# ScalarE's order in the first expert block: rounding of the last slice ahead of the negative part of this one

**Profile.** One profiled execution on the slowest core, in us unless ns is written; L12 is line 12 of the kernel. 1 busy time (PEld: TensorE's weight loads), 2 busy tenths in 40 slices (PEclk: granted clock), 3 DMA queues, 4 the chain that ended last, 5 costly groups with the idle time before them and its releaser, 6 DMA issues.

```text
span 953.9 us, 12284 instructions
## 1 busy us (share of the span) xinstructions
PE 937.5 (98%) x4362; PEld 781.6 (82%) x4362; DVE 789.5 (83%) x905; ACT 677.9 (71%) x926; POOL 167.5 (18%) x191
## 2 busy tenths in 40 slices
PE   7989999999999999999999999999999999999998
PEld 7868878888888878888788888888888888888887
DVE  5579998998998998888788788789779888887776
ACT  3569998998998999999655555555546545655554
POOL 3594331332332541033000000000000000000000
PEclk9999999999999999999999999999999999999999
DMA  9700120311112447122210110110011011000101
GB/s 258 220 8 18 50 105 1 111 45 58 54 45 100 144 154 318 68 78 78 78 40 0 45 45 1 34 53 2 1 45 45 1 39 44 1 1 1 45 1 39
DMA packets 14655, 59.02 MB, mean 62 GB/s; under 512 B 3923, under 2 KB 5103, under 8 KB 11009
## 3 DMA queue, kind: packets, MB, share of 16 engines
q1 hardware_dynamic: 10642, 32.27, 10.1%
q0 software_dynamic: 3952, 25.97, 7.3%
HBM read 34.33 MB, written 23.90 MB: 61 GB/s over the span
## 4 chain that ended last, share of the span: by engine, by line
PE 86%; DVE 7%; ACT 3%; issue 3%; DMA 0%; DVEq 0%; SPq 0%; ACTq 0%
PE ACC L752 9%; PE ACC L754 9%; PE ACC L753 9%; PE PQ L665 8%; PE PQ L667 8%; PE PQ L666 8%; PE ACC L707 6%; PE ACC L714 6%; PE ACC L708 6%; PE PQ L565 3%; DVE Gl L1100 3%; DVE G L1077 2%; PE PQ L617 2%; PE PQ L640 2%; PE PQ L639 2%
## 5 line engine op out<-in xcount | busy, mean ns | idle before, releaser
L707 PE MATMUL ACC<-Gh,W 128*128 128x512 f32 x368 | 142.8, 388 | 4.5 <-ACT Gh L870 2.4
L708 PE MATMUL ACC<-Gh,W 128*128 128x512 f32 x368 | 142.0, 386 | 0.0
L1100 DVE SCALAR_TENSOR_TENSOR Gl<-G,Gh 128x1024 fp32r<-128x1024 f32 (+1 forms) x95 | 118.0, 1242 | 23.7 <-ACT Gh L870 23.3
L1102 DVE TENSOR_TENSOR Gl<-G,Gh 128x1024 fp32r<-128x1024 f32 (+1 forms) x94 | 113.0, 1202 | 17.5 <-ACT Gh L872 17.1
L872 ACT ACTIVATE Gh<-G 128x1024 fp32r<-128x1024 f32 (+1 forms) x96 | 100.3, 1045 | 36.1 <-DVE G L1092 30.5
L752 PE MATMUL ACC<-Gh,W 128*128 128x512 f32 (+1 forms) x324 | 124.7, 385 | 0.4 <-DVE Gl L1220 0.4
L754 PE MATMUL ACC<-Gh,W 128*128 128x512 f32 (+1 forms) x324 | 124.5, 384 | 0.0
L753 PE MATMUL ACC<-Gl,W 128*128 128x512 f32 (+1 forms) x324 | 124.5, 384 | 0.0
L1077 DVE SCALAR_TENSOR_TENSOR G<-H,G 128x1024 f32<-128x1024 f32 (+1 forms) x95 | 121.8, 1283 | 0.0
L1092 DVE SCALAR_TENSOR_TENSOR G<-H,G 128x1024 f32<-128x1024 f32 (+1 forms) x95 | 114.5, 1205 | 3.2
L977 ACT ACTIVATE PQ<-PQ 128x512 f32<-128x512 f32 x48 | 27.9, 582 | 111.9 <-PE PQ L667 111.9
(11 more groups left out here) (136 smaller groups left out, 1823.0 us busy)
## 6 DMA issues: line engine op xcount, KB each, us to landing
w_scratch<-stage POOLq DMA_DIRECT2D x4, 1792.0 KB, 7.2
xr<-in_x SPq DMA_DIRECT2D x16, 384.0 KB, 11.3
W3a<-w_scratch POOLq DMA_DIRECT2D x3, 1792.0 KB, 11.0
y_scratch<-y_st SPq DMA_DIRECT2D x5, 1024.0 KB, 4.3
y_in<-y_scratch SPq DMA_DIRECT2D x5, 1024.0 KB, 4.7
out_y<-y_st SPq DMA_DIRECT2D x5, 1024.0 KB, 3.9
raw<-in_w POOLq DMA_DIRECT2D x16, 256.0 KB, 5.7
w_scratch<-stage POOLq DMA_DIRECT2D x4, 1024.0 KB, 4.9
```

The costliest lines, as they stand in the source:

```text
L707: mm(o, W2[:, f, 0, sl], Gh[:, j, c:c + w], start=f == 0, stop=False)
L708: mm(o, W2[:, f, 1, sl], Gh[:, j, c:c + w], start=False, stop=False)
L1100: stt(Gl[:, j, 0:n], G[:, j, 0:n], bias, f32(Gh[:, j, 0:n]), ALU.add, ALU.subtract).then_inc(lo_ready, 1)
```

**Timings so far.**

| what | value |
|---|---|
| time, median of 3 | 955.79 us |
| the profiled execution: its time, span | 955.71 us, 953.9 us |
| PE busy | 937.5 us (98%) |
| DVE busy | 789.5 us (83%) |
| ACT busy | 677.9 us (71%) |
| POOL busy | 167.5 us (18%) |
| granted TensorE clock | 1.0 |

**Reference program.**

```python
X = fft(fft(x, axis=1), axis=2).real               # x: 2 x 3008 x 256
x = X.reshape(6016, 256)
h = x @ w_in                                       # 256 -> 2048
g = where(h > 0, h, exp(minimum(h, 0)) - 1)        # ELU
x = g @ w_out                                      # 2048 -> 256
h = x @ w3                                         # second expert, 256 -> 2048
y = (maximum(h, 0) + alpha * minimum(h, 0)) @ w4   # alpha: one for each of the 2048
```

**Modification.** Two statements of ScalarE's loop over the slices change places. For slice s, the rounding of slice s-1 (`g_hi(s - 1, -1.0)`) is issued ahead of the negative part of slice s (`neg(s)`), which the exponential of s still follows. The other engines' programs and every wait stay as they are. At the slice behind a flip, where the rounding was made in the iteration before, and for the last slice nothing changes place.

```diff
                 if s > 2 and not flip_next and s + 1 < S1:
                     copy_q(s + 1)
-                neg(s)
                 if s < S1 - 1 and not after_flip:
                     g_hi(s - 1, -1.0)
+                neg(s)
                 if flip_next:
                     eo_hi(t + 1, 0)
                 exp_neg(s)
```

**After the run.** Change in run time: +3.5%.

| | before | after |
|---|---|---|
| time, median of 4 runs each | 956.4 us | 988.46 us (987.54 to 994.73) |
| ratio after/before | | 1.0349, 95% interval 1.0334 to 1.0365 |
| span of the profiled execution | 953.9 us | 985.7 us |

The kernel is 3.5% slower, 32 us where 15 had been forecast. The direction was right; the time lies above the range.

A forecast was written before the change was run, and what follows sets the result against it. TensorE sets the first block's pace, 4.08 us a slice; the new ring takes about 4.24. Three sections 14 us, the first 5, the last mostly absorbed, less about 2: 17 us more; predicted 971 us, 8 in 10 between 960 and 980.

The forecast's parts named there:

- a ring over two engines: First block: rounding of s-1 waits for VectorE's ELU, that for the exponential; the negative part now stands behind the rounding.
- the length of the ring: Exponential 1.05, VectorE 1.22, two handovers of 0.03, rounding 0.95, negative part 0.95: about 4.24 us, 0.16 over TensorE's slice.
- The sum: Whole kernel: the lateness of all sections, less stalls already there, makes 17 us more, nearly all on the path to the end.
- the three stretches between flips: Three sections of the first block, each 15 x 0.22 + 1.4 = 4.7 us late, nearly all paid: 14 us.
- the longer first one: The first block's first section, longer than the three others counted: 5 us more.
- stalls that were there already: Stalls present before the change, taken off the sum: about 2 us.
- lengthened ELUs: VectorE rows disturbed by GpSimd: the mean is 1.28 us, not 1.22, adding 0.06 us a slice to the ring.
- VectorE's copies of y: At each tile's start VectorE copies y for 1.28 us inside the ring, some 1.4 us late in all.
- The last tile: The last section's lateness was to be mostly absorbed by buffered slices.
- the buffered slices: Slices finished ahead, about 2.8 us of them, which were to absorb most of the last section's lateness.
- 0.8 us of delay: At flips, the negative part before the first EO copy takes 0.8 us of 0.9 us of room before TensorE goes on.
- The way to the other side: Strongest contrary case: buffers and ScalarE's idle gaps absorb all lateness, earlier remainder removes small stalls: 954.5 us; chance of faster 0.04.

**Why the prediction was right in kind and half as large as it had to be.**

**The main cause.** The swap closes a ring over two engines. The rounding of a slice needs VectorE's ELU, the ELU needs the exponential, the negative part now stands behind the rounding in ScalarE's order, and the next exponential needs the negative part. Once round takes 4.40 us, and TensorE's 18 matmuls of a slice take 4.08. This was forecast, and it holds: with the negative part cut from 1024 to 768 columns, which takes 0.21 us out of the ring, the kernel took 973.29 us in place of 988.46, and with 512 columns, which brings the ring under TensorE's pace, 957.79. Cutting as much from a ScalarE operation outside the ring changed nothing (988.96 us), and putting one of 0.61 us into it took the kernel to 1025.53 us.

**The step that failed: the length of the ring.** The sum had "about 4.24 us, 0.16 more than TensorE's slice" (its terms add up to 4.23). Measured was 4.40, 0.32 more: the excess of a slice was twice what was written. Of the missing 0.16 us, 0.12 lie between the negative part and the exponential. The forecast took 0.95 us from start to start, read off the old timeline, where another operation stood between the two. Side by side the exponential must wait for its input's end, and the starts are 1.07 us apart (278.76 and 279.83). The rest are a few hundredths: rounding to negative part 0.97 instead of 0.95, exponential to ELU 1.10 instead of 1.08, ELU to rounding 1.26 instead of 1.25. A stretch between two starts holds for the pair of neighbours at which it was read. The page *ScalarE: Activation LUTs* of the Trainium skill, in its section on what ACT_TABLE_LOAD costs, gives an overlap of about 93 ns for back-to-back ACTIVATEs; the trace agrees for operations that don't depend on each other (a rounding of 1.06 us and the next start 0.97 us later) and shows that a dependent pair doesn't have it (1.05 us, and the next start 1.07 us later).

What that mistake weighs can be estimated from the kernel with 768 columns, which got back 15.2 us for 0.21 us of ring, 72 us for each us: 0.16 x 72 = 11.5 us of the 15 us between the sum's loss of 17 and the measured 32. (The predicted time, 971 us, is only 15.2 above the time before, less than the sum.)

**What else the ring takes: the time won back.** The forecast reckoned the excess over TensorE's 4.08 alone. Before the change ScalarE could run a slice in 3.94 us and so won back what a tile start (a slice of 4.89 us) or a slow operation had cost. With the ring no slice from slice 3 to the last tile takes less than 4.39 us, and these delays stay. That is why cutting the ring from 4.19 to about 3.97 us gave as much as the cut before it, though only 0.11 us of it lay over the pace.

**Stretch by stretch.** The sum had 14 us for the three stretches between flips, 5 for the longer first one and next to nothing for the last, less 2 for stalls that were there already. Measured, as differences between the two traces, so that old stalls are already taken off, were 18.9, 8.5 and 2.8 us, and 1.8 more at the change of blocks and behind it. A stretch between flips was to cost 15 x 0.16 = 2.4 us for the ring, 0.9 for lengthened ELUs and 1.4 for VectorE's copies of y, 4.7 in all. The starts of the exponentials in the trace after give 12 x 0.32 = 3.8 for the ring and 0.2 at the flip, 0.8, 1.5 and 2.7 for lengthened ELUs (before the change the third stretch had lost 1.0 as well), and 1.0 for the tile start (5.05 against 4.08); together 5.8, 6.5 and 6.7 us, and measured were 5.7, 6.5 and 6.7. So the ring was too short in the sum, lengthened ELUs were put too low for two of three stretches, and the tile start too high. The terms for lengthened ELUs and for the tile start were read from the trace and not tested by a run of their own.

**The last tile was taken as absorbed.** The forecast let the buffered slices swallow it. From slice 72 to 95 the kernel took 2.8 us longer: six slices behind the last flip still follow each other every 4.40 us, and nothing swallowed the difference.

**The flips were right as the place, and rightly small as a cause.** TensorE waited 10.1 us at the four flips for the next tile's EO, its transformed input. The swap at the flips alone cost 1.7 us (957.76 us, against 956.05 before in those runs), the swap everywhere else 28.7 us (984.75). The forecast let 0.8 us of delay fit into 0.9 us of room; the 1.7 us show that not all of it did, but it is little.

**The tile starts.** TensorE waited 9.8 us there. But with the old order kept in the two slices in which the finished tile is copied, the kernel took 987.63 us, within the noise of the change. The copies make one slice of a tile long in either order (4.89 us before, 5.05 after); the order of these two slices doesn't save it.

**The way to the other side.** For 954.5 us the buffers and ScalarE's gaps would have had to take up all the lateness. The forecast put the buffered slices at 2.8 us, a fixed amount that no run measured; at 0.32 us a slice it would be spent after nine slices.

**What to carry to other kernels.**

When two operations of one engine change places, write down every ring that the new order closes over the other engines, from one operation back to itself a slice later, and compare its length with the pace of the engine that sets the time; a busy share of 70% says nothing about it. Add dependent neighbours at their full duration and not at the distance at which independent ones start, and remember that two buffers close rings too: of the orders tried here, the one that put the rounding behind both others ran into a ring of 4.46 us through the buffer that the remainder still read. An excess over the pace, even of 0.11 us, is paid in each slice, while buffers pay once, and it shows up at a few rendezvous points that are not its cause. A ring also takes away the room in which delays of single slices are won back: at 3.97 us against 4.08 enough of it was left here; how much is needed was not tried.

**What the runs showed of the hardware.**

In the trace after the change, TensorE's clock fell once for some 3.5 us. The windows view of five single microseconds (us, then busy time and count of PE, PEld, DVE, ACT and POOL, then granted clock, DMA share and GB/s):

```profile
361.00:362.00 1.00, 0.00 (x0) 0.00 (x0) 1.00 (x2) 0.97 (x2) 0.00 (x0) 1.00 1.07 262
362.00:363.00 1.00, 0.09 (x1) 0.12 (x2) 1.00 (x3) 1.00 (x3) 0.00 (x0) 1.00 0.74 213
364.00:365.00 1.00, 1.00 (x4) 0.81 (x3) 0.59 (x2) 1.00 (x2) 0.62 (x1) 0.50 0.41 168
366.00:367.00 1.00, 1.00 (x4) 0.81 (x3) 1.00 (x1) 0.97 (x2) 0.91 (x2) 0.50 1.05 426
369.00:370.00 1.00, 1.00 (x6) 0.84 (x5) 0.89 (x2) 0.99 (x2) 0.99 (x1) 1.00 0.00 0
```

It is the time just behind the longest wait at a tile start (2.42 us, up to 362.91). The granted clock was 0.50, the lower of its levels (1.2 GHz of 2.4), while the matmuls went on every 0.43 us in place of 0.23. If the wait brought it on, it cost TensorE more than its own length, by at most some 1.7 us, the sum of what was not granted from 363 to 368 (0.03 + 3 x 0.50 + 0.17). That it did is not shown: the other waits of that trace, the flips' of up to 3.1 us among them, are followed by no such stretch (every other window of 20 us has 1.00).

Nor does the clock explain the 32 us. The four executions after the change took 987.54, 987.70, 989.22 and 994.73 us at mean granted clocks of 0.998, 0.993, 0.995 and 0.991: the second was granted 0.5% less than the first, some 5 us in 986, and took 0.2 us longer. The most that was not granted, 0.9% in the last, is some 9 us. Whether the clock has a part in the 994.73 was not looked into.

Of the 95 executions of VectorE's ELU (L1077) in the trace after, 76 took at most 1.24 us and 19 took 1.26 to 2.33. Each of the 19 overlapped an instruction of GpSimd, and none without such an overlap was slow. Not every overlap slows it: the one at 290.37 took 1.22 us with GpSimd busy all the time. Before the change 18 were slow, all of them with an overlap too, and the mean was the same (1.283 against 1.286 us); what the change took away was the room to win them back.
